# Prologue and first tile of an attention and two-layer MoE kernel in another order

**Profile.** How to read it: one execution, slowest core, us unless ns; L and a number is a source line. 1 busy time by engine, 2 the same in 40 slices (tenths; PEclk the granted TensorE clock), 3 DMA queues, 4 the chain that set the end, 5 groups by cost and what they waited for, 6 DMA issues and landing times.

```text
span 897.4 us, 16048 instructions
## 1 busy us (share of the span) xinstructions
PE 877.8 (98%) x6259; PEld 815.6 (91%) x6259; DVE 629.8 (70%) x958; ACT 452.7 (50%) x1079; POOL 453.0 (50%) x252
## 2 busy tenths in 40 slices
PE   9999999999999999999999998999999999999997
PEld 7788999999999999999999987888889889888895
DVE  4677767766775776645155897888877887787775
ACT  6566454644546445453467544444543543455442
POOL 8779978788684976857860251433111401150000
PEclk9999999999999999999999999999999999999999
DMA  9754152321414221101389976332522353224222
GB/s 311 235 191 144 45 164 87 98 87 40 153 72 139 85 72 42 45 27 52 125 294 363 324 257 234 118 118 95 188 94 97 106 194 119 96 95 142 94 95 93
DMA packets 37915, 121.85 MB, mean 136 GB/s; under 512 B 3936, under 2 KB 11104, under 8 KB 33104
## 3 DMA queue, kind: packets, MB, share of 16 engines
q1 hardware_dynamic: 37840, 120.83, 39.1%
HBM read 97.75 MB, written 23.07 MB: 135 GB/s over the span
## 4 chain that ended last, share of the span: by engine, by line
PE 75%; DVE 17%; POOL 3%; ACT 2%; issue 2%; DMA 1%; DVEq 0%; ACTq 0%; POOLq 0%
PE bank L780 21%; PE bank L829 21%; PE bank L1878 12%; PE bank L1828 12%; DVE g_lo L1728 3%; DVE sp_err L1710 3%; DVE sp_err L1716 3%; DVE sp_exp L1721 2%; PE bank L337 2%; POOL prod L513 2%; DVE sp_err L1708 2%; DVE g_hi L1726 2%; PE bank L675 1%; POOL w_lo L858 1%; PE bank L1797 1%
## 5 line engine op out<-in xcount | busy, mean ns | idle before, releaser
L513 POOL TENSOR_TENSOR prod<-sc,vt 128x1344 f32<-128x1344 f32 x42 | 134.8, 3235 | 58.8 <-DVE sc L501 50.2
L1878 PE MATMUL bank<-wo_ring,g_hi 128*128 128x512 f32 x512 | 160.7, 395 | 1.9 <-DVE g_lo L1728 1.8
L780 PE MATMUL bank<-x_hi,w_hi 128*128 128x288 f32 x508 | 155.1, 305 | 3.6 <-DVE g_lo L818 3.6
L818 DVE TENSOR_TENSOR g_lo<-bank,g_hi 128x288 fp32r<-128x288 f32 x128 | 58.2, 456 | 135.7 <-ACT g_hi L813 135.5
L829 PE MATMUL bank<-g_hi,w_hi 128*128 128x288 f32 x512 | 151.6, 296 | 0.0
L829 PE MATMUL bank<-g_lo,w_hi 128*128 128x288 f32 x512 | 151.1, 295 | 0.0
L829 PE MATMUL bank<-g_hi,w_lo 128*128 128x288 f32 x512 | 151.1, 295 | 0.0
L780 PE MATMUL bank<-x_lo,w_hi 128*128 128x288 f32 x508 | 150.7, 297 | 0.0
L780 PE MATMUL bank<-x_hi,w_lo 128*128 128x288 f32 x508 | 150.7, 297 | 0.0
L467 POOL TENSOR_TENSOR prod<-qt,kt 128x1344 f32<-128x1344 f32 x42 | 130.5, 3119 | 21.4 <-DVE sc L474 17.9
L1399 ACT ACTIVATE sp_abs<-bank 128x512 f32<-128x512 f32 x72 | 42.5, 590 | 171.7 <-DVE bank L1738 153.0
(11 more groups left out here) (153 smaller groups left out, 1984.6 us busy)
## 6 DMA issues: line engine op xcount, KB each, us to landing
wo_ring<-wo_scratch SPq DMA_DIRECT2D x32, 1024.0 KB, 4.7
w_raw<-in_w SPq DMA_DIRECT2D x32, 512.0 KB, 5.4
qk<-in_qk_grp SPq DMA_DIRECT2D x12, 576.0 KB, 5.3
kt<-in_k_loc SPq DMA_DIRECT2D x7, 960.0 KB, 5.3
vt<-in_v_loc SPq DMA_DIRECT2D x7, 960.0 KB, 4.7
vg<-in_v_grp SPq DMA_DIRECT2D x16, 320.0 KB, 3.5
s_scratch<-s_part SPq DMA_DIRECT2D x5, 1024.0 KB, 6.2
x_scratch<-ys SPq DMA_DIRECT2D x32, 144.0 KB, 3.2
```

Of the source, the lines that this page charges most:

```text
L513: nc.gpsimd.tensor_tensor(dst, pb, win, ALU.mult).then_inc(prod_ready[m % 2], 1)
L780: last = nc.tensor.matmul(h_ps[f % 2][:, 0:NT], w[:, f, wc], x[:, T % 2, kc], start=(kc == 0 and i == 0), stop=(kc == KC - 1 and i == 2))
L818: nc.vector.tensor_tensor(g_lo[:, f % 2], h_ps[f % 2][:, 0:NT], g_hi[:, f % 2].bitcast(F32), ALU.subtract).then_inc(g_ready, 1)
L1878: last = nc.tensor.matmul(y_ps[m][:], g[:, n % 4, gc], wo_ring[:, k % 2, int(second), lo], start=(u == 0 and c < 2 and j == 0), stop=(u == ...
```

**Starting point.**

| what | value |
|---|---|
| time, median of 3 runs | 901.91 us (901.2 to 902.94) |
| profiled execution: its time, its span | 899.4 us, 897.4 us |
| busy: TensorE, VectorE, ScalarE, GpSimd | 877.8, 629.8, 452.7, 453.0 us |
| TensorE busy in 80 to 100 us, granted clock there | 17.97 us, 0.91 |

**Task.**

```python
# attention, B 4, H 8, S 576, D 64, factor 4
q_d, k_d, v_d = means over 4 neighbours along S (144 positions left)
out_up = repeat(softmax(q_d k_d^T / 8) v_d, 4 along S)
out_local = softmax(q k^T / 8 where |i - j| < 4) v
x = (out_up + out_local) as 2304 tokens x 512
# layer 1, then layer 2: w_in 512 x 2048, w_out 2048 x 512
h = relu(x @ w_in1);  x = (h * h) @ w_out1
h = x @ w_in2;  out = (relu(h) + log1p(exp(-|h|))) @ w_out2
```

**Patch.** Nothing of what is computed changes. The order of the calls changes on all engines in the prologue and in tile 0. The loads of tile 1's keys and queries stand ahead of the first weights. The sums over v of the prologue go from two GpSimd additions for a pair to one VectorE reduction for it. The remainders of weight chunks 4, 6 and 8 go from VectorE to GpSimd. On TensorE the `keep_busy` matmul calls go from 90 to 36. The ScalarE order and the later part of the VectorE and TensorE orders are left out below; they are rearranged in the same manner.

```diff
@@ -284,7 +282,7 @@
         y2_stored = [sem(f"y2_stored{i}") for i in range(2)]
 
 
-        LO_DVE = (4, 6, 8, 10, 12, 14)
+        LO_DVE = (10, 12, 14)
         LO_POOL = tuple(f for f in range(FC) if f not in LO_DVE)
 
         def lo_ready1(f):
@@ -313,17 +311,10 @@
             nc.gpsimd.tensor_tensor(qk0[:, j].rearrange("p s g -> p (s g)"), two[:, :, 0], two[:, :, 1],
                                     ALU.add).then_inc(qk0_pooled, 1)
 
-        def first_pool_v(pool, j):
-            pool.wait_ge(first_vg[j], 16)
-            pool.wait_ge(mask_done, 1)
-            if j:
-                pool.wait_ge(v0_pooled, j)
-            two = vg0[0:GH, j].rearrange("g m (t f) -> g (m t) f", f=2)
-            nc.gpsimd.tensor_tensor(pairs_v0[:].rearrange("g m t -> g (m t)"), two[:, :, 0], two[:, :, 1],
-                                    ALU.add).then_inc(pairs_v0_ready, 1)
-            pool.wait_ge(pairs_v0_ready, j + 1)
-            nc.gpsimd.tensor_tensor(vd0[:, j].rearrange("g m h d -> g (m h d)"), pairs_v0[:, :, 0],
-                                    pairs_v0[:, :, 1], ALU.add).then_inc(v0_pooled, 1)
+        def first_pool_v(dve, j):
+            dve.wait_ge(first_vg[j], 16)
+            nc.vector.tensor_reduce(vd0[:, j].rearrange("g m h d -> g (m h d)"), vg0[0:GH, j], AX_X,
+                                    ALU.add).then_inc(v0_pooled, 1)
 
         def first_masks(a):
             a.wait_ge(ident_done, 2)
@@ -991,38 +982,38 @@
             first_load(0)
             first_load(1)
             first_load_v(0)
+            first_load_v0()
             first_load(2)
+            first_load_v(1)
             first_load(3)
-            first_load_v(1)
             first_load_v(2)
+            first_load_v(3)
+            local_load_qk(1)
             weight_load(sp, 0, w1)
-            local_load_qk(1)
-            first_load_v0()
             weight_load(sp, 1, w1)
             weight_load(sp, 2, w1)
             weight_load(sp, 3, w1)
+            pair_load_qk(4)
             weight_load(sp, 4, w1)
-            first_load_v(3)
-            pair_load_qk(4)
             weight_load(sp, 5, w1)
+            pair_load_v(4)
             weight_load(sp, 6, w1)
             weight_load(sp, 7, w1)
-            pair_load_v(4)
             local_load_v(1)
+            weight_load(sp, 8, w1)
             pair_load_qk(5)
-            weight_load(sp, 8, w1)
             first_room_free()
             weight_load(sp, 9, w1)
             weight_load(sp, 10, w1)
             weight_load(sp, 11, w1)
+            pair_load_v(5)
             weight_load(sp, 12, w1)
+            weight_load(sp, 13, w1)
+            weight_load(sp, 14, w1)
+            weight_load(sp, 15, w1)
             pair_load_qk(6)
-            weight_load(sp, 13, w1)
-            pair_load_v(5)
-            weight_load(sp, 14, w1)
             local_load_qk(2)
             pair_load_v(6)
-            weight_load(sp, 15, w1)
             local_load_v(2)
             output_store(0)
             pair_load_qk(7)
@@ -1142,24 +1133,23 @@
             first_pool(pool, 0)
             local_mask(pool)
             first_pool(pool, 1)
-            first_pool_v(pool, 0)
             first_pool(pool, 2)
-            first_pool_v(pool, 1)
             first_pool(pool, 3)
+            score_mult(pool, 1, 0)
             weight_lo(pool, 0, 0, w_lo_pool)
-            first_pool_v(pool, 2)
-            score_mult(pool, 1, 0)
             score_mult(pool, 1, 1)
             score_mult(pool, 1, 2)
-            first_pool_v(pool, 3)
-            score_mult(pool, 1, 3)
             weight_lo(pool, 1, 0, w_lo_pool)
             weight_lo(pool, 2, 0, w_lo_pool)
             weight_lo(pool, 3, 0, w_lo_pool)
+            score_mult(pool, 1, 3)
             score_mult(pool, 1, 4)
+            weight_lo(pool, 4, 0, w_lo_pool)
+            weight_lo(pool, 5, 0, w_lo_pool)
             score_mult(pool, 1, 5)
-            weight_lo(pool, 5, 0, w_lo_pool)
+            weight_lo(pool, 6, 0, w_lo_pool)
             weight_lo(pool, 7, 0, w_lo_pool)
+            weight_lo(pool, 8, 0, w_lo_pool)
             weight_lo(pool, 9, 0, w_lo_pool)
             value_mult(pool, 1, 0)
             value_mult(pool, 1, 1)
@@ -1167,12 +1157,12 @@
             value_mult(pool, 1, 2)
             value_mult(pool, 1, 3)
             value_mult(pool, 1, 4)
+            value_mult(pool, 1, 5)
             weight_lo(pool, 13, 0, w_lo_pool)
-            value_mult(pool, 1, 5)
             weight_lo(pool, 15, 0, w_lo_pool)
+            x_split_lo(pool, 1)
             score_mult(pool, 2, 0)
             score_mult(pool, 2, 1)
-            x_split_lo(pool, 1)
             score_mult(pool, 2, 2)
             score_mult(pool, 2, 3)
             score_mult(pool, 2, 4)
...
@@ -1572,88 +1562,89 @@
                             pool_qk(dve, A_next + 1)
 
             first_max(dve, 0)
+            first_pool_v(dve, 0)
             pair_max(dve, 0)
+            first_max(dve, 1)
             first_norm(dve, 0)
-            first_max(dve, 1)
             pair_norm(dve, 0)
             first_turn_copy(dve, 0)
             pair_turn_copy0(dve)
             first_norm(dve, 1)
             pair_max(dve, 1)
             first_max(dve, 2)
+            first_pool_v(dve, 1)
             first_turn_copy(dve, 1)
             pair_norm(dve, 1)
+            first_pool_v(dve, 2)
+            first_norm(dve, 2)
+            first_split_lo(dve, 0)
+            pair_max(dve, 2)
+            pair_up(dve, 0)
             first_max(dve, 3)
-            first_norm(dve, 2)
-            pair_max(dve, 2)
+            first_turn_copy(dve, 2)
+            first_pool_v(dve, 3)
             pair_norm(dve, 2)
-            first_split_lo(dve, 0)
-            pair_up(dve, 0)
             score_sum(dve, 1, 0)
+            first_split_lo(dve, 1)
+            pair_up(dve, 1)
+            pair_max(dve, 3)
             first_norm(dve, 3)
-            first_split_lo(dve, 1)
-            pair_max(dve, 3)
-            first_turn_copy(dve, 2)
-            pair_up(dve, 1)
             score_sum(dve, 1, 1)
+            first_turn_copy(dve, 3)
             pair_norm(dve, 3)
             first_split_lo(dve, 2)
             pair_up(dve, 2)
-            first_turn_copy(dve, 3)
+            score_sum(dve, 1, 2)
             pool_qk(dve, 4)
-            score_sum(dve, 1, 2)
+            pool_v(dve, 4)
...
@@ -1885,90 +1876,80 @@
 
             keep_busy(pe, 6)
             first_scores(pe, 0)
-            keep_busy(pe, 3)
-            pair_scores(pe, 0)
-            keep_busy(pe, 1)
             first_scores(pe, 1)
-            keep_busy(pe, 12)
+            pair_scores(pe, 0, (0,))
+            pair_scores(pe, 0, (1,))
+            keep_busy(pe, 14)
+            pair_scores(pe, 1, (0,))
             first_turn(pe, 0)
-            keep_busy(pe, 1)
             pair_turn(pe, 0)
-            keep_busy(pe, 3)
-            pair_scores(pe, 1, (0,))
+            first_scores(pe, 2)
+            pair_scores(pe, 1, (1,))
+            pair_scores(pe, 2, (0,))
+            first_x(pe, 0)
+            first_turn(pe, 1)
             keep_busy(pe, 2)
-            pair_scores(pe, 1, (1,))
-            first_turn(pe, 1)
-            first_scores(pe, 2)
-            keep_busy(pe, 14)
+            first_scores(pe, 3)
             pair_turn(pe, 1)
-            first_scores(pe, 3)
-            keep_busy(pe, 10)
-            pair_scores(pe, 2)
-            first_x(pe, 0)
-            keep_busy(pe, 3)
+            pair_scores(pe, 2, (1,))
             pair_scores(pe, 3, (0,))
             first_turn(pe, 2)
-            keep_busy(pe, 10)
+            first_x(pe, 1)
+            keep_busy(pe, 8)
             pair_turn(pe, 2)
-            first_x(pe, 1)
-            keep_busy(pe, 4)
             pair_scores(pe, 3, (1,))
             first_hidden_in(pe, (0,))
+            first_x(pe, 2)
+            first_turn(pe, 3)
             first_hidden_in(pe, (1,))
-            first_turn(pe, 3)
-            keep_busy(pe, 3)
-            first_x(pe, 2)
             keep_busy(pe, 6)
             pair_turn(pe, 3)
-            keep_busy(pe, 3)
             first_hidden_in(pe, (2,))
-            keep_busy(pe, 1)
...
```

More of the change, by code:

```diff
@@ L96, in build @@
         pairs0 = sb("pairs0", [P, 2, S // 2])
-        pairs_v0 = sb("pairs_v0", [GH, 2 * 2 * D, 2])
         qk0 = sb("qk0", [P, KC, 2, G])
@@ L215, in build @@
         qk_pooled = sem("qk_pooled")
-        pairs_v0_ready = sem("pairs_v0_ready")
         v0_pooled = sem("v0_pooled")
@@ L1305, in _ @@
             first_exp(a, 1)
-            weight_hi(a, 0, 0)
             pair_exp(a, 1)
             first_exp(a, 2)
+            first_split_hi(a, 0)
             pair_turn_copy(a, 1)
+            weight_hi(a, 0, 0)
             pair_exp(a, 2)
-            first_split_hi(a, 0)
             first_exp(a, 3)
-            weight_hi(a, 1, 0)
             first_split_hi(a, 1)
             pair_turn_copy(a, 2)
+            weight_hi(a, 1, 0)
+            weight_hi(a, 2, 0)
```

(123 more changed lines are left out.)

**Effect.** The edit hardly moved the run time (+0.44%).

The changed kernel took 905.36 us (median, 904.04 to 905.86) against 901.56 us for the kernel before in the same session: a ratio of 1.0044, 95% interval 1.0024 to 1.0065. It is slower by 0.4%, where I had forecast 893 us. The profiled execution took 905.24 us, its span is 903.1 us.

The account below looks back on a forecast made before the run. TensorE bounds the whole kernel, but GpSimd sets the pace up to tile 1: 9.3 us idle and 6.6 us of sums saved, 7.2 us of remainders added, 8.7 us gained. 901.9 less 8.7 gives 893 us, range 886.5 to 901.5 us.

Parts of the forecast that it names:

- The fillers hide slack, and TensorE leaves the prologue several microseconds earlier: Prologue on TensorE: fillers are about 20 of 130 us; with 54 of 90 calls gone it leaves several microseconds earlier.
- The change can take GpSimd's 9.3 us of idle time away: GpSimd before tile 1: idle of 3.38 us for a score sum and 5.92 us for a rounded weight can go.
- Loading tile 1's keys early lets the products start sooner: Prologue loads: products start sooner, no size given; the first weights are delayed but have slack behind the prologue.
- four sums over v less save GpSimd 6.6 us: GpSimd before tile 1: four dropped sums over v of 1.65 us each save 6.6 us together.
- TensorE has 9 us of stalls besides, so it can follow; GpSimd sets the gain: TensorE, tile 0 to tile 1's start: 9 us of stalls let it follow GpSimd, whose balance of 8.7 us sets the gain.
- Three remainders more on GpSimd cost 7.2 us: GpSimd before tile 1: three added remainders of 2.39 us each cost 7.2 us.
- The strongest way to a slower time: GpSimd's idle stays, three remainders outweigh four sums by 0.6 us, about 903 us; slower by over 0.2% at 0.14.

**Why the prediction was wrong.**

The forecast was 893 us, a gain of 8.7 us that GpSimd would set; the kernel took 905.36 us against 901.56 us. The main cause: in the changed order one VectorE instruction, the remainder of weight chunk 10 with two inputs in SBUF, took 15.11 us where an equal one right behind it took 1.21 us, because GpSimd ran from before it until 64.24 us without a gap and kept it out. TensorE stood 10.78 us behind it. With two waits that make GpSimd pause for VectorE's remainders, and nothing else, the kernel took 895.81 us, 0.56% faster than before; with that remainder and the one of chunk 12 given one input (a copy, their subtraction left out) it took 896.37 us.

- *The fillers hide slack, and TensorE leaves the prologue several microseconds earlier.* Right. Tile 0's second `hidden_in` starts at 41.47 us instead of 48.77 us, 7.3 us earlier.
- *The change can take GpSimd's 9.3 us of idle time away, since the weights are rounded in another order.* The idle did go: from its first score product at 22.95 us to 64.24 us GpSimd ran without a gap. The step that failed is to count this as pure gain. The unbroken run is what shut VectorE out, and GpSimd then idled 10.85 us for tile 1's softmax, which VectorE could not reach.
- *Loading tile 1's keys early lets the products start sooner, and four sums over v less save GpSimd 6.6 us.* Failed too. GpSimd's first score product started at 22.95 us against 22.74 us, after 5.38 us of idle for the load of tile 1's queries (the lines stand below the list). That load stands ahead of the first weights, but two others of 672 and 320 KB were put ahead of it for one of 512 KB; it was issued at 5.44 us and took 17.44 us to land, where before it was issued at 5.24 us and took 15.4 us. Three of the four sums had stood ahead of this point, so dropping them gained nothing. GpSimd was through with the products and remainders ahead of tile 1's values at 64.24 us instead of 70.01 us: 5.8 us, not 8.7. With the two waits it was through at 66.22 us, 3.8 us earlier, and the kernel took 895.81 us against 900.39 us for the kernel before in that session, 4.6 us less: without the hold-up too the forecast was too high. What an earlier load would give was not tried.
- *TensorE has 9 us of stalls besides, so it can follow; GpSimd sets the gain.* Failed. The stalls of the kernel before were 7.9 us there (4.7 us of waits, 3.2 us of matmuls at the lower clock), and they grew. TensorE's waits for `g_lo` went from 3.6 to 15.9 us: 10.78 us are the hold-up, 3.20 us a wait behind a score sum, and 1.9 us fall in tile 1's first steps; the last two belong to the new order, since the kernel with the two waits has them as well. The clock stood at 0.50 after the long wait. The sum from the two timelines up to tile 1's fourth `hidden_in`, which starts at 123.85 us instead of 118.46 us: 7.3 us gained ahead of tile 0; waits of 16.1 us (15.9 and 0.2 for a copy) against 4.7 us (3.6 and 1.1 for an attention sum), 11.4 us lost; four groups of 12 matmuls that ran mostly at half clock in either kernel took 10.8 against 9.6 us, 1.2 us lost. Together 5.3 us slower; the start is 5.4 us later, and the two spans differ by 5.7 us.
- *Three remainders more on GpSimd cost 7.2 us.* The size was right (2.35 us for a remainder), but it does not decide: with the old split of the remainders, and GpSimd 7.2 us lighter, the kernel still took 904.67 us, since another remainder was then held for 12.16 us.
- *The strongest way to a slower time: GpSimd's idle stays, as it waits for VectorE and ScalarE, 903 us.* The direction and GpSimd's late idle were there, the reason was not: VectorE did not lag by its own work.

GpSimd's first score product, before and after:

```profile
22.74 6.01 POOL L467 TENSOR_TENSOR prod<-qt,kt 128x1344 f32<-128x1344 f32 x2
```

```profile
22.95 3.04 POOL L458 TENSOR_TENSOR prod<-qt,kt 128x1344 f32<-128x1344 f32 x1 [5.38 <-DMA qt<-in_q_loc]
```

The prediction treated the engines as tied by semaphores alone. The trace of before held the warning: remainders on VectorE there last from 1.21 to 3.25 us for the same 1024 elements, the long ones beside a product or a remainder of GpSimd. Two of the six:

```profile
49.85 3.25 DVE L858 TENSOR_TENSOR w_lo<-w_raw,w_hi 128x1024 fp32r<-128x1024 f32 x1
...
78.33 1.21 DVE L858 TENSOR_TENSOR w_lo<-w_raw,w_hi 128x1024 fp32r<-128x1024 f32 x1
```

The Trainium skill has the rule, in "SBUF — State Buffer", section "Who interferes with whom": a VectorE instruction with two SBUF inputs contends with a GpSimd instruction that reads SBUF, and a reduction does not. The traces agree: 15.11 us with two inputs, 1.22 us for a reduction of the same elements.

One reading to beware of: the chain of waits of the changed kernel leaves TensorE from 118.11 to 123.85 us, and I first took this for a second stall of 5.7 us. TensorE's timeline has 2.1 us of idle in that stretch (1.33, 0.21 and 0.58 us). The chain follows what released the last instruction; it is no timeline of one engine.

**What to carry to other kernels.**

An order that keeps GpSimd busy without a gap can starve VectorE: ahead of such a run, look for VectorE instructions with two SBUF inputs that stand in front of something TensorE needs, and compare each one's duration with its shortest in the trace. Then make GpSimd pause for them by a wait, or give them one SBUF input where the computation allows it; here two waits turned 0.44% slower into 0.56% faster. Moving the two remainders later on VectorE (901.59 us) or giving three of GpSimd's back to VectorE (904.67 us) only changed which instruction was caught. And a load that is moved forward in the queue pays only if it lands sooner; here tile 1's queries landed at 22.88 us instead of 20.6 us, so look at the landing, not at the order.

**What the runs showed of the hardware that was not expected.**

The hold lasted longer than one GpSimd instruction: five ends of GpSimd instructions passed between 50.21 and 64.24 us before VectorE's remainder got through, and with chunks 4, 6 and 8 back on VectorE the remainder of chunk 4 was kept out from 45.98 to 57.06 us. Yet in other places VectorE gets in at the next end: in the kernel with the two waits, the remainder of chunk 12 started to wait at 53.24 us and ended at 56.79 us, 1.08 us after a score product, ahead of a GpSimd remainder that did not wait for it. What decides between the two was not found; in the one kernel where GpSimd waited for VectorE's result, VectorE got in. The profile counts the held time as VectorE busy, so the busy share (71% of the span after, 70% before) does not show it.
